# Attention ahead of a mixture of experts: two heads share one transposed k and q, with scores in one group per step and new orders on all engines

### What does this kernel compute?

```python
def attention(q, k, v, g_q, g_k):
    q_n, k_n = rmsnorm(q, g_q), rmsnorm(k, g_k)
    scores = (1 / sqrt(64)) * q_n @ k_n.T
    attn = exp(scores - max(scores))
    attn = attn / (sum(attn) + 1e-9)
    return attn @ v

x = attention(...).transpose(0, 2, 1, 3).reshape(1792, 768)
x = experts(x)          # top-1 of 8 experts by cosine logits, relu, 768 -> 1024 -> 768
h = x @ w_in            # 768 -> 2048
out = maximum(0.01 * h, h) @ w_out
```

### What was edited?

Two heads form a pair. One k transpose of four tiles places head 2m in the upper 64 rows and head 2m+1 in the lower, and q is laid out alike, so a matmul on the upper rows computes scores of one head and its neighbour on the lower rows those of the other. A step handles four tiles, two of each head, so two steps make a pair and there are still 48 steps; k is transposed in odd steps and q in even ones. All twelve score matmuls of a step stand in one group. Every engine has a new order. The buffers of raw q and k go from 4 to 6, those of the transposed exponentials from 2 to 4; x_tok holds 12 heads in place of 48, and each store of it waits for the one before.

```diff
--- before.py
+++ after.py
-    LAG = 9
-    EARLY = 2
-    V_LAG = 5
+    RAW = 6
+    DIRECT = 6
...
-        qk_raw = [sb(f"qk_raw{w}", [R, 2, T, D]) for w in range(4)]
+        qk_raw = [sb(f"qk_raw{w}", [R, 2, T, D]) for w in range(RAW)]
...
-        q_n = [sb(f"q_n{u}", [R, T, D]) for u in range(2)]
+        q_n = [sb(f"q_n{u}", [R, T, 2, D]) for u in range(2)]
-        qT_hi = [sb(f"qT_hi{u}", [P, S // 2], F32R) for u in range(2)]
-        qT_lo = [sb(f"qT_lo{u}", [P, S // 2], F32R) for u in range(2)]
-        neg_max = [sb(f"neg_max{u}", [R, T]) for u in range(2)]
-        sums = [sb(f"sums{u}", [R, T]) for u in range(2)]
+        qT_hi = [sb(f"qT_hi{u}", [P, S], F32R) for u in range(2)]
+        qT_lo = [sb(f"qT_lo{u}", [P, S], F32R) for u in range(2)]
+        neg_max = [sb(f"neg_max{u}", [R, 4]) for u in range(2)]
+        sums = [sb(f"sums{w}", [R, T]) for w in range(4)]
         sums_eps = [sb(f"sums_eps{u}", [R, T]) for u in range(2)]
         eps_sum = sb("eps_sum", [R, T])
         inv_sums = [sb(f"inv_sums{u}", [R, T]) for u in range(2)]
-        probs = sb("probs", [R, T, S])
-        pT_hi = [sb(f"pT_hi{u}", [R, T, S], F32R) for u in range(2)]
-        pT_lo = [sb(f"pT_lo{u}", [R, T, S], F32R) for u in range(2)]
+        probs = sb("probs", [R, 4, S])
+        pT_hi = [sb(f"pT_hi{w}", [R, T, S], F32R) for w in range(4)]
+        pT_lo = [sb(f"pT_lo{w}", [R, T, S], F32R) for w in range(4)]
...
-        ps_s = ctx.enter_context(nc.psum_tensor("ps_s", [P, T, 512], F32))
+        ps_s = ctx.enter_context(nc.psum_tensor("ps_s", [P, 4, 512], F32))
...
+        def stores(n):
+
+            return n + 1 + (n + 1) // H
+
+        def last_tile(n):
+
+            return 4 * (2 * (n // 2) + 1) + 2 + n % 2
...
+                if n > 0:
+                    sp.wait_ge(s_x_out, 16 * stores(n - 1))
+                sp.dma_start(x_dest[:, :, b, h * D:(h + 1) * D], x_tok[:, :, h, 0:D]).then_inc(s_x_out, 16)
...
-            def norm_k(n, u):
-                if n < EARLY:
-                    return
-                pool.wait_ge(s_r, n + 1)
-                pool.wait_ge(s_kn, min(n, EARLY))
-                if n > 1:
-                    pool.wait_ge(s_trk, n - 1)
+            def norm_k(m):
+                pool.wait_ge(s_r, 2 * m + 2)
+                if m > 1:
+                    pool.wait_ge(s_trk, m - 1)
                 for a in range(2):
-                    last = pool.tensor_tensor(k_nn[u][:, :, a, :], qk_raw[n % 4][:, 1, :, :], factors(u, 1), ALU.mult)
+                    n = 2 * m + a
+                    last = pool.tensor_tensor(k_nn[m % 2][:, :, a, :], qk_raw[n % RAW][:, 1, :, :], factors(n, 1), ALU.mult)
                 last.then_inc(s_kn, 1)
 
-            def norm_q(n, u):
-                pool.wait_ge(s_r, n + 1)
-                if n < EARLY:
-                    pool.wait_ge(s_kn, n + 1)
-                if n > 1:
-                    pool.wait_ge(s_trq, n - 1)
-                pool.tensor_tensor(q_n[u][:, :, :], qk_raw[n % 4][:, 0, :, :], factors(u, 0), ALU.mult).then_inc(s_qn, 1)
+            def norm_q(m):
+                pool.wait_ge(s_r, 2 * m + 2)
+                if m > 1:
+                    pool.wait_ge(s_trq, m - 1)
+                for a in range(2):
+                    n = 2 * m + a
+                    last = pool.tensor_tensor(q_n[m % 2][:, :, a, :], qk_raw[n % RAW][:, 0, :, :], factors(n, 0), ALU.mult)
+                last.then_inc(s_qn, 1)
...
+            invert_rms(0, 0)
+            invert_rms(1, 1)
+            norm_emb()
+            invert_rms(2, 0)
+            invert_rms(3, 1)
+            norm_k(1)
+            norm_q(1)
+            invert_rms(4, 0)
+            invert_rms(5, 1)
+            for s in range(N + 2):
+                if s + 6 < N:
+                    fold_squares(s + 6, s % 2)
+                if s % 2 == 0 and s // 2 + 2 < N // 2:
+                    norm_k(s // 2 + 2)
+                if s % 2 == 1 and (s + 3) // 2 < N // 2:
+                    norm_q((s + 3) // 2)
+                if 0 <= s - 2 < N:
+                    split_v(s - 2, s % 2)
+                    guard_sums(s - 2)
+                if 0 <= s - 1 < N:
+                    high_v(s - 1, (s - 1) % 2)
+                if s + 6 < N:
+                    invert_rms(s + 6, s % 2)
+                tables(s)
 
         def values_bank(n):
 
-            return ps_tr[:, 0:S] if n == N - 1 else ps_ux[:, 0:S]
+            return {N - 2: ps_s[:, 0, 0:S], N - 1: ps_s[:, 1, 0:S]}.get(n, ps_ux[:, 0:S])
+
+        def output_bank(n):
+
+            return ps_tr if n == N - 1 else ps_ux
 
         def on_tensor(pe):
...
+            def scores(s):
+
+                m, u = s // 2, s // 2 % 2
+                for j in range(2):
+                    if s > 0:
+                        pe.wait_ge(s_exp, 4 * (s - 1) + 2 * j + 2)
+                    if j == 0 and s % 2 == 0:
+                        pe.wait_ge(s_qlo, m + 1)
+                    t = 2 * (s % 2) + j
+                    for i, (qT, kT) in enumerate(((qT_hi, kT_hi), (qT_hi, kT_lo), (qT_lo, kT_hi))):
+                        for a in range(2):
+                            rows = slice(a * D, (a + 1) * D)
+                            last = pe.matmul(ps_s[0:R, 2 * j + a, 0:S], qT[u][rows, t * R:(t + 1) * R], kT[u][rows, :], start=i == 0, stop=i == 2)
+                    last.then_inc(s_s, 2)
+
+            def transpose_k(m):
+                pe.wait_ge(s_kn, m + 1)
+                if m > 0:
+                    pe.wait_ge(s_qlo, m)
                 for t in range(T):
-                    last = pe.transpose(ps_tr[:, t * R:(t + 1) * R], k_nn[u][:, t, :, :].rearrange("p a d -> p (a d)"), ident[0:R, 0:R])
+                    last = pe.transpose(ps_tr[:, t * R:(t + 1) * R], k_nn[m % 2][:, t, :, :].rearrange("p a d -> p (a d)"), ident[0:R, 0:R])
                 last.then_inc(s_trk, 1)
 
-            def transpose_q(n, u):
-                pe.wait_ge(s_qn, n + 1)
-                pe.wait_ge(s_klo, n + 1)
-                for g in range(T // 2):
-                    two = q_n[u][:, 2 * g:2 * g + 2, :].rearrange("p a d -> p (a d)")
-                    last = pe.transpose(ps_tr[:, g * R:(g + 1) * R], two, ident[0:R, 0:R])
+            def transpose_q(m, out):
+                pe.wait_ge(s_qn, m + 1)
+                if m > 0:
+                    pe.wait_ge(s_klo, m + 1)
+                for t in range(T):
+                    last = pe.transpose(out[:, t * R:(t + 1) * R], q_n[m % 2][:, t, :, :].rearrange("p a d -> p (a d)"), ident[0:R, 0:R])
                 last.then_inc(s_trq, 1)
 
-            def transpose_p(n, u, t):
-                pe.wait_ge(s_exp, n * T + t + 1)
-                if n * T + t - 1 > 0:
-                    pe.wait_ge(s_plo, n * T + t - 1)
+            def transpose_p(s, i):
+                pe.wait_ge(s_exp, 4 * s + i + 1)
+                if 4 * s + i > 1:
+                    pe.wait_ge(s_plo, 4 * s + i - 1)
                 for c in range(T):
-                    last = pe.transpose(ps_pt[0:R, t % 2, c * R:(c + 1) * R], probs[:, t, c * R:(c + 1) * R], ident[0:R, 0:R])
+                    last = pe.transpose(ps_pt[0:R, i % 2, c * R:(c + 1) * R], probs[:, i, c * R:(c + 1) * R], ident[0:R, 0:R])
                 last.then_inc(s_pt, 1)
 
-            def values(n, u, part):
+            def values(n, part):
                 out = values_bank(n)
                 if part == 0:
                     if n == 0:
                         pe.wait_ge(s_mix, 2)
-                    if 0 < n < N - 1:
+                    if 0 < n < N - 2:
                         pe.wait_ge(s_xc, n)
-                    pe.wait_ge(s_plo, (n + 1) * T)
+                    pe.wait_ge(s_plo, last_tile(n) + 1)
                     pe.wait_ge(s_vhl, n + 1)
                 for c in range(part * T // 2, (part + 1) * T // 2):
-                    lhsT = v_hl[u][:, c, :, :].rearrange("p a d -> p (a d)")
-                    pe.matmul(out, lhsT, pT_hi[u][:, c, :], start=c == 0, stop=False)
-                    last = pe.matmul(out, lhsT, pT_lo[u][:, c, :], start=False, stop=c == T - 1)
+                    lhsT = v_hl[n % 2][:, c, :, :].rearrange("p a d -> p (a d)")
+                    pe.matmul(out, lhsT, pT_hi[n % 4][:, c, :], start=c == 0, stop=False)
+                    last = pe.matmul(out, lhsT, pT_lo[n % 4][:, c, :], start=False, stop=c == T - 1)
                 if part == 1:
                     last.then_inc(s_u, 1)
 
-            def outputs(n, u):
+            def outputs(n):
                 pe.wait_ge(s_uc, n + 1)
-                if n == N - 1:
+                if n == N - 2:
                     pe.wait_ge(s_xc, n)
                 for t in range(T):
-                    last = pe.matmul(ps_ux[0:R, t * X:(t + 1) * X], u_sb[:, t * R:(t + 1) * R],
+                    last = pe.matmul(output_bank(n)[0:R, t * X:(t + 1) * X], u_sb[:, t * R:(t + 1) * R],
                                      mix[:, n % H, :], start=True, stop=True)
```

(316 more changed lines are left out.)

156 lines of the change are left out of this document (34 added, 122 removed).

### What does the profiler show before the change?

The page is one execution under the profiler, slowest core; times in us unless marked ns, Lnnn a source line. Parts: engine busy times, 40 slices in busy tenths (PEclk is TensorE's granted clock), DMA queues, the critical chain, the costliest instruction groups (busy, mean ns, idle before and its releaser), DMA issues. The chain is left out here.

```text
span 1183.9 us, 22379 instructions
## 1 busy us (share of the span) xinstructions
PE 1174.1 (99%) x7163; PEld 1059.1 (89%) x7163; DVE 978.2 (83%) x1380; ACT 821.1 (69%) x1574; POOL 569.1 (48%) x635
## 2 busy tenths in 40 slices
PE   9999999999999999999999999999999999999998
PEld 7888888878788998999989989899999999999997
DVE  6999999999789999999999998888534887883353
ACT  6999999999766877877778777655434754433343
POOL 7998888888334667666777762311101010000010
PEclk9999999999999999999999999999999999999999
DMA  2244333322123743764465105444237532203353
GB/s 75 62 138 120 107 101 107 90 76 60 32 63 119 256 161 135 267 257 144 161 225 176 55 14 187 118 138 121 74 100 231 172 105 67 81 27 86 114 165 105
DMA packets 101314, 144.83 MB, mean 122 GB/s; under 512 B 32136, under 2 KB 72840, under 8 KB 101200
## 3 DMA queue, kind: packets, MB, share of 16 engines
q1 hardware_dynamic: 94880, 112.96, 31.0%
q0 software_dynamic: 6160, 30.44, 7.8%
q10 hardware_dynamic: 160, 0.00, 0.0%
HBM read 205.83 MB, written 19.34 MB: 190 GB/s over the span
## 5 line engine op out<-in xcount | busy, mean ns | idle before, releaser
L996 ACT CAST w_hi<-w_raw 128x768 fp32r<-128x768 f32 (+1 forms) x294 | 249.7, 930 | 17.4 <-DMA w_raw<-moe_w_in 9.9
L1231 DVE TENSOR_TENSOR w_lo<-w_raw,w_hi 128x1024 fp32r<-128x1024 f32 x85 | 185.4, 2216 | 1.3 <-ACT w_hi L996 1.2
L811 POOL TENSOR_TENSOR w_lo<-w_raw,w_hi 128x1024 fp32r<-128x1024 f32 x41 | 103.0, 2515 | 101.0 <-ACT w_hi L996 101.0
L1239 DVE TENSOR_TENSOR w_lo<-w_raw,w_hi 128x768 fp32r<-128x768 f32 x127 | 134.3, 1119 | 0.0
L1759 POOL DMA_INDIRECT out_rows<-o_sb,out_index x4 | 4.1, 1013 | 266.2 <-DVE y_sb L2108 203.5
L436 ACT ACTIVATE probs<-ps_s,neg_max 112x448 f32<-112x448 f32 x192 | 123.1, 652 | 0.0
L506 DVE TENSOR_REDUCE neg_max<-ps_s 112x2 f32<-112x896 f32 x96 | 104.1, 1085 | 20.5 <-PE ps_s L298 20.4
L936 PE MATMUL ps_y<-w_hi,hT_hi 128*128 128x384 f32 x336 | 116.9, 348 | 0.0
L512 DVE TENSOR_TENSOR pT_lo<-ps_pt,pT_hi 112x448 fp32r<-112x448 f32 x192 | 113.6, 611 | 1.5 <-ACT pT_hi L445 1.3
L937 PE MATMUL ps_y<-w_lo,hT_hi 128*128 128x384 f32 x336 | 113.2, 337 | 0.0
L938 PE MATMUL ps_y<-w_hi,hT_lo 128*128 128x384 f32 x336 | 113.1, 337 | 0.0
(11 more groups left out here) (391 smaller groups left out, 3433.9 us busy)
## 6 DMA issues: line engine op xcount, KB each, us to landing
w_raw<-moe_w_in SPq DMA_DIRECT2D x80, 1536.0 KB
out_raw<-moe_w_out_in SPq DMA_DIRECT2D x63, 384.0 KB, 3.1
in_raw<-moe_w_in_in SPq DMA_DIRECT2D x16, 384.0 KB
raw_odd<-moe_w_in_in SPq DMA_DIRECT2D x16, 384.0 KB
qk_raw<-q_in SPq DMA_DIRECT2D x48, 112.0 KB, 2.0
qk_raw<-k_in SPq DMA_DIRECT2D x48, 112.0 KB, 2.2
v_raw<-v_in SPq DMA_DIRECT2D x48, 112.0 KB, 2.0
x_rows<-x_tok SPq DMA_DIRECT2D x48, 112.0 KB, 2.6
```

What stands on the lines that cost most here:

```text
L811: pool.tensor_tensor(w1_lo[:, c, :], w1_raw[:, c, :], w1_hi[:, c, :].bitcast(F32), ALU.subtract).then_inc(s_w1plo, 1)
L996: act.copy(out[:, c, :], raw[:, c, :]).then_inc(s_hi, 1)
L1231: dve.tensor_tensor(w1_lo[:, c, :], w1_raw[:, c, :], w1_hi[:, c, :].bitcast(F32), ALU.subtract).then_inc(s_w1lo, 1)
L1239: dve.tensor_tensor(w2_lo[:, c, :], w2_raw[:, c, :], w2_hi[:, c, :].bitcast(F32), ALU.subtract).then_inc(s_w2lo, 1)
```

### What were the times without the change?

| what | value |
|---|---|
| busy over the span | TensorE 1174.1 us (99%), VectorE 978.2 (83%), ScalarE 821.1 (69%), GpSimd 569.1 (48%) |
| busy from 100 to 200 us (100 us) | TensorE 100.00, weight loads 81.27, VectorE 94.15, ScalarE 96.25, GpSimd 86.38 |
| granted TensorE clock | 1.00 in every stretch |
| start of the first scores | 15.81 us |
| row maxima of two tiles (L506) | 96 of 1085 ns |
| low part of the transposed exponentials (L512) | 192 of 611 ns |

### What happened to the run time?

The edit cost 2.7% of the run time.

The changed kernel takes 1217.05 us (median of 4 runs, 1214.93 to 1219.53) against 1185.45 us before (1183.91 to 1186.14). The ratio is 1.0268, 95% interval 1.0253 to 1.0284: slower by 31.6 us. The profiled execution has a span of 1214.9 us.

A forecast was written before the change was run, and what follows sets the result against it. The prediction took TensorE's stream to bound attention before, and a 6.86 us loop through four engines after. 22 us more over 48 steps, less about 1.5 us at the start, gave 1185 + 21 = 1206 us, range 1189 to 1216.

The forecast's parts named there:

- What bounds attention before: Attention of the kernel before, 6.4 us per head: TensorE's almost hole-free stream, not a latency, was said to bound it.
- The work saved: TensorE in attention: two of four k transposes per head fall away, 0.2 to 0.3 us; throughput alone gives about 6.05 us.
- The loop: Attention step: latencies from one first exponential through four engines to the next were said to total 6.86 us against 6.4.
- The multiplication by 48: All attention steps: 0.47 us more per step, times 48, was booked as 22 us more.
- The start: Beginning of attention: about 1.5 us was said to be gained back, because the first scores serve two heads.
- The sum: Whole kernel: 22 us more in the steps, about 1.5 us gained back, so 1185 + 21 = 1206 us.
- later stages: Stages behind attention: said to be untouched, with no time booked for them.
- The way it might have ended on the other side: Attention steps: latencies looser than read, TensorE, 0.35 us lighter per head, still sets the step; 1168 us, faster 0.2.

### Why the forecast of a slower kernel held and its size did not

**The main cause is a loop of latencies through four engines that closes within one step.** The changed kernel issues fewer instructions on each engine (7031 matmuls against 7163, 1526 on ScalarE against 1574, 1332 on VectorE against 1380, 583 on GpSimd against 635), and a step takes 6.83 us where the kernel before took 6.39 us per head. First exponential, four transposes, outputs group, four transposes, scores, row maximum, low-part subtractions, last transposes, high-part copies, next exponential: the starts read from the trace after lie 0.79 + 0.43 + 0.84 + 0.47 + 0.97 + 1.00 + 0.76 + 0.61 + 0.96 = 6.83 us apart. It is shown by one exchange: with VectorE doing the first two subtractions ahead of the next row maximum, and not one instruction less anywhere, the step fell to 6.35 us and the kernel from 1217.05 to 1193.38 us, three quarters of the 31.6 us loss.

**What bounds attention before.** The prediction said TensorE's stream, with almost no holes: busy for all of the 100 us from 100 to 200, and no long waits. That fits the result: when the work per step became less and the waits more, it became slower, and TensorE's busy time in 100 us fell to 95.09. One line of the waits before, from 100 to 300 us, seems to speak against it, the same wait of 0.3 us for an exponential that the exchange on VectorE leaves:

```profile
PEld ps_pt L322 <- ACT probs L436: 9.7, 31, 0.3
```

There it holds nothing up: those transposes start 0.29 us after the last score matmul (204.99 to 205.28 us), and the transposes of the other tile pair, which wait for nothing that the profile shows, start 0.31 us after theirs (202.13 to 202.44).

**The work saved.** The prediction put TensorE's stream at 6.05 us per step after the change. Its rows gave 0.2 to 0.3 us for the k transposes that fall away, and it booked 0.35. With the exchange on VectorE the step was 6.35 us, of which TensorE waited 0.30 for an exponential, so the stream is 6.05. The term holds as an amount of work. As a saving in time it was never reached: with VectorE out of the loop, a loop over ScalarE and TensorE alone (exponential to transposes 0.79, TensorE's stream to the last transposes 4.10, to the copies 0.58, two copies 0.85) still took 6.32 us. With the exponential moved ahead of the last high-part copy as well, and the late square sum of the first step moved, TensorE's wait for the exponential turned into one for the copy of u (9.1 us in 29 steps), and the step stayed at 6.35 us.

**The loop.** Predicted 6.86 us per step, measured 6.83. Single links differ by up to 0.1 us and cancel: the first transposes came 0.79 us after the start of the exponential, not 0.87, and the second ones took 0.47 us to the scores, not 0.40.

**The multiplication by 48.** The prediction multiplied 0.47 us by 48 steps, 22.6 us. The steady step lost 0.44 us, and there are 47 intervals between first exponentials, so the loop is worth 20.7 us.

**The start is the step that failed.** The prediction booked 1.5 us of gain there, as the first scores serve two heads. The first exponential did come 3.57 us earlier (14.62 us against 18.19). Then the first three steps took 27.7 us, 7.2 us more than three steps of 6.83, while the first three heads of the kernel before took 16.9 us, 2.3 us less than three of its steady 6.39. So the fourth step began 7.3 us behind (42.35 us against 35.04). The loop accounts for 1.3 of them, and 6.0 us are a loss of the start where 1.5 us of gain had been booked. VectorE's new order puts the square sum of head 6 ahead of the second step's row maximum, and GpSimd, still busy with the first heads, delivers its input late: VectorE waited 4.07 us for it and TensorE stood for 4.52 us. The granted clock went to 0.50, which is 1.2 GHz, at about 22.4 us, while TensorE stood, and stayed there for 17.1 us, where the kernel before had no such stretch in attention. Four transposes took 0.95 us at 24.44 us, where four took 0.55 at 10.12 us with the clock at 1.00. By the Trainium skill (TensorE: Matmul & The Clock Gate, Part 1, "What's actually happening") the throttled state is the default and activity releases it. The trace agrees as far as it goes: the clock fell in a stretch without matmuls, and it returned at about 39.5 us, when TensorE had been busy throughout since 36 us. With the square sum moved to the end of the step 3.6 us came back, though the clock fell there too; with the hole filled by transposes whose results are not used 13.7 us at the lower clock went and 2.3 us came back. So the square sum's place is worth 3.6 of the 6.0 us. The rest is not taken apart: no run had both the wait and the lower clock gone, and TensorE's k transposes of the second step still waited 1.5 us for the low part of q. Why the first heads before went faster than the steady ones was not tried.

**The sum.** In the profiled executions the spans differ by 31.0 us: 20.7 (steady step) + 6.0 (start) + 1.3 (the last interval before, 5.11 us and not 6.39; the changed kernel keeps 6.83 to the end) + 0.9 (three intervals of 7.2 us in the changed kernel, at a reduction of the logits, less small differences) + 0.9 (end of attention) + 1.3 (later stages), which is 31.1 by rounded terms. The prediction had 22.6 - 1.5 = 21 us. So 7.5 of the missing 10 us are the start, the loop was put 1.9 us too high, and the last three terms and the last interval before, together 4.4 us, were put at nothing. What makes the later stages 1.3 us longer was not tried.

**The way it might have ended on the other side**, a loop looser than read with 1168 us, was given one chance in five. In these orders even the kernel with all three exchanges took 1188.77 us, 0.3% slower than the one before. Pairing heads removes work here, and in the orders tried TensorE could not turn it into time.

### What carries over to other kernels?

When engines run fixed orders, walk from one instruction of a step to the same one of the next through every wait and every predecessor in an order, and add start-to-start distances: here that gave 6.86 us for a measured 6.83, and showed which two instructions to exchange. Behind a loop that is cut look for the next one, with every value that a group needs (here the copy of u beside the exponential); the expectations for the exchange on VectorE, for the one on ScalarE and for the kernels that combine edits promised 11 to 19 us too much, because the next loop was not walked. And read the first steps apart from the steady ones: an instruction whose input comes late at the start holds up everything behind it in its engine's order, even if it costs nothing later. Compare the first and the last step of both kernels too, not only the steady ones: here they made 7.3 of the 31 us.

### What was not expected of the hardware?

- 17.1 us at the lower TensorE clock cost little. The matmuls of the early steps are spread thinly (69 from 22 to 40 us, 145 in the kernel before), and 13.7 us more at 2.4 GHz, with the hole filled by transposes, gave back 2.3 us.
- The clock stayed at 0.50 from 28 to 32 us although TensorE's busy time there was 3.94 of 4 us; busy time at the lower clock includes the slower pace of the array (0.95 us for four transposes that take 0.55 at 1.00). It came back at about 39.5 us.
- The two exchanges of VectorE added up almost exactly (27.3 against 26.4 us), the third, on ScalarE, hardly at all: alone it gave 6.4 us and on top of the others 1.8.
